# Prologue loads that wait for the landing of earlier loads

**Profile.** How to read it: one execution, slowest core, us unless ns; L and a number is a source line. 1 busy time by engine, 2 the same in 40 slices (tenths; PEclk the granted TensorE clock), 3 DMA queues, 4 the chain that set the end, 5 groups by cost and what they waited for, 6 DMA issues and landing times.

```text
span 479.0 us, 10661 instructions
## 1 busy us (share of the span) xinstructions
PE 470.4 (98%) x4457; PEld 411.1 (86%) x4457; DVE 201.0 (42%) x492; ACT 182.7 (38%) x413; POOL 176.5 (37%) x196
## 2 busy tenths in 40 slices
PE   8899999999999999999999999999999999999996
PEld 4688888899999988888988889899999898888895
DVE  5564656334332244553335545433552432322322
ACT  5586687533222233333323433333222322222222
POOL 1499675842222233532414234232223222131321
PEclk9999999999999999999999999999999999999999
DMA  8997224113000015131115310000300046650001
GB/s 307 385 385 274 77 101 136 32 53 133 0 0 1 0 53 182 53 103 34 51 31 185 103 49 4 3 1 18 133 0 2 0 178 240 241 177 1 1 1 68
DMA packets 20130, 45.49 MB, mean 95 GB/s; under 512 B 2538, under 2 KB 4204, under 8 KB 20080
## 3 DMA queue, kind: packets, MB, share of 16 engines
q1 hardware_dynamic: 19696, 44.40, 26.4%
q10 hardware_dynamic: 288, 0.38, 0.3%
q0 software_dynamic: 96, 0.02, 0.0%
HBM read 36.19 MB, written 8.78 MB: 94 GB/s over the span
## 4 chain that ended last, share of the span: by engine, by line
PE 96%; DVE 1%; DMA 1%; issue 1%; POOL 0%
PE bank L1208 42%; PE bank L1234 42%; PE bank L1039 4%; PE bank L987 3%; PE bank L1007 2%; PE bank L1145 1%; PE bank L1126 1%; DMA qk<-in_qk_dram 1%; PE bank L1219 1%; POOL prob_first L1922 0%; DVE prob_first L1359 0%; DVE row_max L1363 0%; PE bank L968 0%; DVE skip_terms L1535 0%; DVE sum_terms L1370 0%
## 5 line engine op out<-in xcount | busy, mean ns | idle before, releaser
L1991 POOL TENSOR_TENSOR g_lo<-act_f,g_hi 128x384 fp32r<-128x384 f32 x96 | 97.4, 1014 | 220.9 <-ACT g_hi L1884 220.8
L1875 ACT ACTIVATE act_f<-act_f,half_col 128x384 f32<-128x384 f32 x96 | 59.2, 616 | 207.1 <-DVE act_f L1604 207.0
L1604 DVE TENSOR_SCALAR act_f<-bank 128x384 f32<-128x384 f32 x96 | 53.4, 556 | 176.7 <-PE bank L1208 168.2
L1208 PE MATMUL bank<-x_hi,win_hi 128*128 128x384 f32 x380 | 86.7, 346 | 0.1
L1234 PE MATMUL bank<-wout_hi,g_hi 128*128 128x512 f32 x285 | 84.2, 403 | 0.0
L1208 PE MATMUL bank<-x_hi,win_lo 128*128 128x384 f32 x380 | 83.4, 337 | 0.0
L1208 PE MATMUL bank<-x_lo,win_hi 128*128 128x384 f32 x380 | 82.5, 334 | 0.0
L1234 PE MATMUL bank<-wout_hi,g_lo 128*128 128x512 f32 x285 | 81.1, 392 | 0.0
L1234 PE MATMUL bank<-wout_lo,g_hi 128*128 128x512 f32 x285 | 81.0, 392 | 0.0
L1884 ACT CAST g_hi<-act_f 128x384 fp32r<-128x384 f32 x96 | 49.2, 512 | 64.6 <-DVE act_f L1607 60.3
L1208 PEld LDWEIGHTS bank<-x_hi,win_hi 128*128 128x128 f32 x380 | 66.5, 188 | 7.3 <-issue 0.8
(11 more groups left out here) (143 smaller groups left out, 307.2 us busy)
## 6 DMA issues: line engine op xcount, KB each, us to landing
w_early<-in_w_dram SPq DMA_DIRECT2D x4, 2048.0 KB, 9.1
out_dram<-y_rows SPq DMA_DIRECT2D x18, 256.0 KB, 2.6
win_raw<-in_w_in_dram SPq DMA_DIRECT2D x16, 256.0 KB, 8.9
wout_raw<-in_w_out_dram SPq DMA_DIRECT2D x16, 256.0 KB, 9.5
y_dram<-y_rows SPq DMA_DIRECT2D x15, 256.0 KB, 2.8
qk<-in_qk_dram SPq DMA_DIRECT2D x6, 608.0 KB, 3.8
qk<-in_qk_dram SPq DMA_DIRECT2D x6, 599.0 KB, 4.7
v<-in_v_dram SPq DMA_DIRECT2D x6, 576.0 KB, 3.7
```

Source lines behind the costliest of these rows:

```text
L1208: mm = pe.matmul(h_ps[s % 2][:, 0:CH], w[:, f, P * k:P * (k + 1)], x[:, k, cols], start=(at == 0 and s >= AHEAD), stop=(at == len(order) - 1))
L1604: dve.tensor_scalar(tile, h_ps[s % 2][:, 0:CH], -1.0, 1.0, ALU.max, ALU.min).then_inc(clip_ready, 1)
L1875: act.activation(tile, tile, ACT.Square, bias=half_col[:, 0:1], scale=0.5).then_inc(square_ready, 1)
L1991: pool.tensor_tensor(g_lo[:, s % RING, :], act_f[:, s % 2, :], g_hi[:, s % RING, :].bitcast(F32), ALU.subtract).then_inc(g_lo_ready, 1)
```

**Timings so far.**

- time, median of 3 runs: 480.88 us (479.59 to 482.54)
- time of the profiled execution: 480.97 us
- its span: 479.0 us
- TensorE busy: 470.4 us, 98% of the span
- VectorE, ScalarE, GpSimd busy: 201.0, 182.7, 176.5 us
- moved by DMA: 45.49 MB, mean 95 GB/s
- DMA rate, 4 to 40 us: 354 to 401 GB/s in each 2 us
- granted TensorE clock: 1.00

**Computes.**

```python
def attention(q, k, v):              # 4 batches, 8 heads, 576 positions, 64 wide
    scores = q @ k.T / sqrt(64)
    # heads 0..3: the last 32 positions; heads 4..7: positions with the same residue mod 32
    scores = where(mask[head], scores, -1e9)
    return softmax(scores) @ v

x = attention(q, k, v).reshape(2304, 512)
h = x @ w_in                          # 512 x 2048
g = where(h >= 1, h, where(h <= -1, 0, (h + 1) ** 2 / 4))
y = g @ w_out                         # 2048 x 512
out = y.copy()                        # then top-1 experts, for rows with y @ w_skip > 0 alone
```

**Change tried.** From the second block of w_in on, SyncE waits before each of its prologue loads until an earlier load has landed. The scores of unit 1 have one filler instead of two, and in ScalarE's list the copy of w_in's block 2 (W2) stands before the rounding of the last unit's values (H3).

```diff
-ACT_BEFORE = "X0 X1 X2 C0 X3 W0 H0 C1 C2 W1 H1 C3 H2 H3 W2"
+ACT_BEFORE = "X0 X1 X2 C0 X3 W0 H0 C1 C2 W1 H1 C3 H2 W2 H3"
...
-FILLERS = {("S", 1): 2, ("S", 2): 1, ("S", 3): 1, ("P", 0): 3, ("V", 0): 6, ("P", 1): 1, ("V", 1): 1, ("V", 2): 1}
+FILLERS = {("S", 1): 1, ("S", 2): 1, ("S", 3): 1, ("P", 0): 3, ("V", 0): 6, ("P", 1): 1, ("V", 1): 1, ("V", 2): 1}
...
             load_w_in(1)
+            sp.wait_ge(v_loaded[0], 16)
             load_w_in(2)
+            sp.wait_ge(v_loaded[1], 16)
             load_w_out(0)
+            sp.wait_ge(win_loaded[0], 16)
             rest_tiles(0)
+            sp.wait_ge(v_loaded[2], 16)
             rest_tiles(1)
+            sp.wait_ge(win_loaded[1], 16)
             load_w_in(3)
+            sp.wait_ge(win_loaded[2], 16)
             load_w_out(1)
             constant(mask_r, "mask_later", mask_r_loaded)
+            sp.wait_ge(wout_loaded[0], 16)
             load_later(0)
+            sp.wait_ge(v_rest_loaded[1], 16)
             load_later(1)
             constant(mask_s, "mask_strided", mask_s_loaded)
             sp.dma_start(w_score[:, :, :], w_score_dram[:, :, :]).then_inc(scores_loaded, 16)
             constant(add_groups, "add_groups", scores_loaded)
             for f in range(4, FT):
+                sp.wait_ge(win_loaded[f - 2], 16)
                 load_w_in(f)
+                sp.wait_ge(wout_loaded[f - 4], 16)
                 load_w_out(f - 2)
```

**Forecast.** TensorE was taken as the limit, busy 470.4 of 479.0 us, leaving only prologue idle time to gain. Gap and filler gave at best -1.5 us; a bit over two thirds, -1.1, gave 479.8 us, range 478.3 to 481.8.

**Outcome.** Change in run time: +1.4%.

The changed kernel took 486.75 us (median of 6 runs, 485.37 to 488.40), the kernel before 481.01 us beside it (6 runs, 479.59 to 482.54). The ratio is 1.014, with a 95% interval of 1.0117 to 1.0164: 5.7 us slower.

What follows compares the result with a forecast made beforehand.

Steps and rivals of the forecast that it cites:

- so the loads should end only a little later: SyncE's prologue loads: with about four under way the queue stays nearly full, so the loads finish only slightly later.
- four loads under way nearly fill the queue: SyncE's load queue: by landing times of 8.9 us per w_in block and 2.6 per store, about four loads nearly suffice.
- the w_in blocks from 4 on are wanted much later than they land: Prologue loads: w_in blocks from 4 on land well before they are wanted; no separate size given.
- The copy of w_in that was moved: ScalarE, before rounding the last unit's values: the copy fits into 2.51 us of idle time and costs nothing.
- The way to the other side: Waits run the queue dry; tiles and w_in blocks land late, TensorE waits some 3 us, giving 484; slower by over 1%: 3%.
- the gain of 1.28 us from the gap in the last prologue unit's values: TensorE, between 19 and 13 matmuls: gap read as waiting for instructions behind loads; may go, up to -1.28 us.
- The cut filler: One of two fillers taking 1.04 us together: about -0.2 us if the scores behind it needn't wait for their tile.

**Why the prediction was wrong.**

The prediction was 479.8 us with a range of 478.3 to 481.8 and 94% for a change within 1%. Measured: 486.75 against 481.01, 1.4% slower.

**The main cause.** SyncE issues in the order of its list. The two q/k tiles that the scores of the second batch need stand on it behind the last w_out block. The change's 32 waits moved their issue from 31.71 to 45.23 us; with the 24 waits of the loop over the blocks 4 to 15 taken out it was at 35.59. TensorE, which wants the first tile at 47.4, stood 4.61 us and then worked at the lower clock for about 3.4 us. With all waits kept and only these two tiles issued ahead of w_in's block 9 the kernel took 479.67 us, as much as the kernel before beside it (479.58; ratio 0.9985, 0.9964 to 1.0006). With the loop's waits taken out and the rest of the change kept it took 479.63.

**The step that failed: "so the loads should end only a little later".** The prediction held that about four loads under way nearly fill the queue, and that the w_in blocks from 4 on are wanted much later than they land. It looked for those who wait for the held-back loads themselves, and found none. It didn't look at what comes after them on the same list. A wait ahead of a load held back every later issue of SyncE, the two tiles too, by 13.5 us. The trace of before showed the place: the q/k tiles are issued at 31.71 us, right behind the last w_out block, and are wanted at 47.99. The Trainium skill, "DMA: Bandwidth & Descriptors", section "Anatomy of one DMA — SWDGE (gpsimd) path", says that any semaphore wait of a DMA is done on the issuing sequencer before dispatch, and that the DMA engines just consume their queues. The trace agrees: in the first 60 us SyncE stands 7.8 us for w_out blocks and 5.8 us for w_in blocks.

**The size that was wrong: four loads under way nearly fill the queue.** This was worked out from the 2.6 us that a 256 KB store takes. In the kernel after, a block took 4.1 to 4.4 us to land, and four blocks of 0.262 MB in 4.1 us are 256 GB/s; the trace has 255 between 24 and 44 us where the kernel before has 386. With six blocks under way the median landing was 4.6 to 4.9 us and the rate 330, the tiles were issued at 39.78 us, and the time was 480.20, within 0.25% of the kernel before. The Trainium skill, in the same page and section, gives about 2.0 us plus the bytes at 436 GB/s for one DMA through GpSimd's path. An estimate from that is 2.6 us for a block and 403 GB/s for four, the same mistake, and the measured 255 decides.

**What was right.** The held-back w blocks themselves are not missed: with the tiles moved forward, the rate was still 289 GB/s and TensorE waited for none of them. The copy of w_in that was moved costs nothing that the times show: with the moved copy and the missing filler alone the ratio was 1.0001 (0.9974 to 1.0029). The way to the other side was named, tiles that land late, but priced at 3 us (484) and given 3%. In the two profiled executions TensorE was 0.70 us ahead up to the tiles, lost 4.68 us at the stall and 1.52 us behind it at the lower clock, 5.50 us in all; the prediction had no term for the clock.

**What was too large: the gain of 1.28 us from the gap in the last prologue unit's values.** The gap was read from one execution, and the prediction took it for TensorE waiting for its own instructions behind the loads. In two other traces without the earlier waits it isn't there at all. In the five traces with them it is 0.15, 0.18 and 0.70 us, and twice it isn't there. So the waits don't decide it, and no gain from them is shown. The traces do bear on what TensorE waits for. A transfer that the profile marks "instruction" (queue q8, one packet of 0.02 MB) begins at 18.0 us in the trace of before, and the matmuls resume at 20.48. In all four traces with the gap they resume 2.4 to 2.5 us after this transfer begins; in the four without it the transfer begins about 2.6 us or more before the same matmul. That fits the reading of the prediction. That the loads delay this transfer doesn't come out: in the two other traces without the waits, with as many loads under way, it begins at 16.0 and 16.4 us. The cut filler, priced at 0.2 us, gave nothing in the changed kernel's trace, since the scores behind it then waited 0.31 us for their own tile; in three of the six traces with one filler they didn't wait and came about 0.4 us sooner after the first scores.

**What stays open.** That the gap is TensorE's wait for its own instructions fits eight traces, but no run moved that transfer by itself. That the lower clock costs 1.52 us is read from the two traces. With 24 transposes put into the stall the profiled run left TensorE idle 2.23 us and the clock fell all the same; of the four runs of that kernel, the two at a granted clock of 1.000 took 484.28 and 485.22 us, the two at 0.995 and 0.992 took 486.33 and 488.35. This speaks for such a price, on few runs.

**What to carry to other kernels.**

Before you put a wait into an engine's list of issues, read what comes later on that list, when it is issued, and when it is wanted: the wait holds that back too. Whatever is wanted soon goes ahead of the held-back loads; another engine's list may serve as well, which no run here tried. Set the number of loads under way by the time that they take to land in company, not by that of one alone: here four blocks of 256 KB gave two thirds of the rate (255 of 386 GB/s) and six gave 330.

**What was not expected of the hardware.**

A stall of 1.64 us left the granted clock at its full level, one of 4.61 us was followed by about 3.4 us at half, which added 1.52 us, a third of the stall again. A stall of 2.23 us behind 2.78 us of back-to-back 128x128 transposes was followed by the lower clock too, in the execution that was profiled; two of the four runs of that kernel have a granted clock of 1.000.

A block of 256 KB took 4.1 us to land with only about four under way, though the rate was then 255 GB/s, well under the 386 that the same loads reach when they are queued without waits.

TensorE can stand still in the middle of a unit with nothing in the profile to release it, and whether it does differs between traces of the same work: 1.28 us in the trace of before, nothing in that of a kernel with the same prologue. What goes with it in all eight traces is when a transfer marked "instruction" begins: where TensorE stood, it resumed 2.4 to 2.5 us later. No run tested this as the cause.
